# Gated attention, MLP and routed experts on one core: routing columns tile by tile, wide products in waits, a move in thirds, scatters before the block end

## The edit

- The routing columns are made one 128-row tile at a time, in five banks and six buffers, rather than three tiles at a time in two sets. ScalarE's `squares2` and `inverse2` of unit 0 stand between other tiles than before, and its `squares` of unit 1 stand before the copy of the finished columns. The wait for that copy moves from the start of the slots to the first `turn_keys`.
- `warm(n)` issues `n` products of 384 columns whose result nobody reads: after each tile of routing columns, and at several places of slot 0. Eight such products stand at the start of the expert block.
- The fourth pair is moved in three parts, each for queries and keys together, as soon as its part is made: 12 DMAs for 8.
- The last three scatters run in the first block and not in the second; the wait for the row stores moves to GpSimd in the second block.
- In the expert block the first products of `up` wait for `x_high` alone, and `x_low` of the first expert comes before `w2_low`.

```diff
--- before.py
+++ after.py
@@ -134,7 +134,7 @@
         empty = gsb[:].rearrange("p n t -> p (n t)")[:, 0:ROW]
         stages = [t.rearrange("p (k f) -> p k f", k=KC) for t in (x1[:].rearrange("p c e -> p (c e)"), vt[:, 1].rearrange("p c e -> p (c e)"),
                                                                   qk2[:, 1, 0, 0:KC * F1 // 4], qk2[:, 1, 1, 0:KC * F1 // 4])]
-        wt = [[asb[:, 0], asb[:, 1], ysb[:]], [bsb[:, 0], bsb[:, 1], att[:, 0].rearrange("p a t -> p (a t)")[:, 0:DM]]]
+        wt = [asb[:, 0], asb[:, 1], bsb[:, 0], bsb[:, 1], ysb[:], att[:, 0].rearrange("p a t -> p (a t)")[:, 0:DM]]
         minus = sb("minus", [P, P], F32R)
         ps = ctx.enter_context(nc.psum_tensor("ps", [P, 8, 512], F32))
 
@@ -149,7 +149,7 @@
 
         UP_A, UP_B, DOWN, SC, UB, KT = 0, 1, 2, 5, 6, 7
         Y, XT = SC, SC
-        WT, WR = (0, 3), 6
+        WT, WR = 5, KT
 
         block = ctx.enter_context(nc.Block())
         L = slice(0, LANES)
@@ -215,11 +215,11 @@
                     sp.wait_ge(s["re_free"], GRP * (u - 1))
                 load_dense(gre[:, par], are_t, u, s["ld_re"][par])
 
-            def move_pair(t, name):
+            def move_part(t, par, i):
 
                 for v in range(2):
                     p = HOFF * v
-                    sp.dma_start(t[p:p + D, PAIR3], t[p + D:p + HOFF, 0:DC]).then_inc(name, 16)
+                    sp.dma_start(t[p + i:p + D:GRP, par, :, PAIR3], t[p + D:p + HOFF, par, :, PARTS[i]]).then_inc(s["moved"], 16)
 
             def move_totals(u):
                 sp.wait_ge(s["gg_made"], u + 1)
@@ -229,12 +229,11 @@
                                  gg[p + D:p + HOFF, 0:GRP].rearrange("p a x c -> p (a x c)")).then_inc(s["gg_moved"], 16)
 
             def move_last_pair(u, par):
-                sp.wait_ge(s["k_made"], 2 * GRP * (u + 1))
-                move_pair(qk2[:, par, 1], s["moved"])
-                move_pair(gim[:, par, 1], s["moved"])
-                sp.wait_ge(s["q_made"], 2 * GRP * (u + 1))
-                move_pair(qk2[:, par, 0], s["moved"])
-                move_pair(gim[:, par, 0], s["moved"])
+                for i in range(GRP):
+                    sp.wait_ge(s["k_made"], 2 * GRP * u + 2 * i + 2)
+                    sp.wait_ge(s["q_made"], 2 * GRP * u + 2 * i + 2)
+                    move_part(qk2, par, i)
+                    move_part(gim, par, i)
 
             def load_part(n):
                 if n >= len(stages):
@@ -262,7 +261,7 @@
             sp.wait_ge(s["pads_ready"], 2)
             move_totals(0)
             move_last_pair(0, 0)
-            sp.wait_ge(s["w_turned"], 12)
+            sp.wait_ge(s["wt_turned"], NF1)
             load_keys(1, 1)
             load_queries(1, 1)
 
@@ -313,8 +312,6 @@
                     move_last_pair(u + 1, 1 - par)
 
             slots_of(slot, NU)(sp)
-            for t in range(CU):
-                sp.wait_ge(s["st_out"][t], 16 * NU)
             sp.wait_ge(s["st_init"], 16 * (TILE // P))
 
 
@@ -370,6 +367,12 @@
                     g = pr * CU + j
                     return t[p, g * CH:(g + 1) * CH]
 
+                def warm(n):
+
+                    if static and u == 0:
+                        for i in range(n):
+                            pe.matmul(ps[:, DOWN + i % CU, 0:TG], wah[:, i % KC, 0:P], wah[:, i % KC, 0:TG], start=True, stop=True)
+
                 def scores(j):
 
                     if j == 0:
@@ -381,22 +384,27 @@
                             pe.wait_ge(s["q_made"], 2 * GRP * u + 2 * pr + 2)
                             pe.wait_ge(s["k_made"], 2 * GRP * u + 2 * pr + 2)
                         if j == 0 and pr == GRP:
-                            pe.wait_ge(s["moved"], 128 * (u + 1))
+                            pe.wait_ge(s["moved"], 64 * GRP * (u + 1))
                         for c, (kf, qf) in enumerate(((k, q), (ki, qi))):
                             for v in range(2):
                                 mm = pe.matmul(ps[:, SC + v, pr * CH:(pr + 1) * CH], lanes(kf, pr, j, v),
                                                lanes(qf, pr, j, v), start=(c == 0), stop=(c == 1))
                                 if pr == PAIRS - 1 and c == 1:
                                     mm.then_inc(s["a_ready"], 1)
+                        if j == 0 and pr < GRP:
+                            warm((10, 10, 20)[pr])
 
                 def turn_keys(j, c):
 
                     if c == 1:
                         pe.wait_ge(s["kt_copied"], 6 * u + 2 * j + 1)
+                    elif static and u == 0 and j == 0:
+                        pe.wait_ge(s["wr_copied"], 1)
                     for pr in range(PAIRS):
                         mm = pe.transpose(ps[:, KT, pr * LANES:(pr + 1) * LANES], lanes((k, ki)[c], pr, j),
                                           con[:LANES, C_ID:C_ID + LANES])
                     mm.then_inc(s["kt_ready"], 1)
+                    warm(3)
 
                 def adds(j):
 
@@ -423,6 +431,7 @@
                                                zst[:LANES, c, pr], start=False,
                                                stop=(c == 1 and pr == PAIRS - 1), skip_group_check=True)
                     mm.then_inc(s["y_ready"], 1)
+                    warm(4)
 
                 def turn_values(j):
 
@@ -430,6 +439,7 @@
                     for c in range(KC):
                         mm = pe.transpose(ps[:, XT, c * P:(c + 1) * P], ysb[:, c * P:(c + 1) * P], ident)
                     mm.then_inc(s["xt_ready"], 1)
+                    warm(8)
 
                 def ranks(batch):
 
@@ -510,39 +520,43 @@
                     mm = pe.matmul(rest, minus[:], wh[:, c, cols], start=False, stop=True)
                 mm.then_inc(s["w_turned"], 1)
 
-            def turn_out(n):
-
-                bank = WT[n % 2]
-                pe.wait_ge(s["ld_part"][n % len(stages)], 16 * (n // len(stages) + 1))
-                if n == 8:
+            def turn_out(f):
+
+                n = 8 + f // KC
+                if f % KC == 0:
+                    pe.wait_ge(s["ld_part"][n % len(stages)], 16 * (n // len(stages) + 1))
+                if f == 0:
                     pe.wait_ge(s["w_split"], 8)
-                if n >= 10:
-                    pe.wait_ge(s["wt_copied"], KC * (n - 9))
-                for k in range(KC):
-                    for c in range(KC):
-                        mm = pe.transpose(ps[:, bank + k, c * P:(c + 1) * P], stages[n % len(stages)][:, k, c * P:(c + 1) * P], ident)
-                mm.then_inc(s["w_turned"], 1)
-
-            def out_logits(n):
-
-                pe.wait_ge(s["wt_copied"], KC * (n - 7))
-                for k in range(KC):
-                    f = KC * (n - 8) + k
-                    for c in range(KC):
-                        mm = pe.matmul(ps[:, WR, f * (E + 1):(f + 1) * (E + 1)], wt[n % 2][k][:, c * P:(c + 1) * P], wr[:, c],
-                                       start=(c == 0), stop=(c == KC - 1))
+                if f >= WT:
+                    pe.wait_ge(s["wt_copied"], f - WT + 1)
+                for c in range(KC):
+                    mm = pe.transpose(ps[:, f % WT, c * P:(c + 1) * P], stages[n % len(stages)][:, f % KC, c * P:(c + 1) * P], ident)
+                mm.then_inc(s["wt_turned"], 1)
+
+            def out_logits(f):
+
+                pe.wait_ge(s["wt_copied"], f + 1)
+                for c in range(KC):
+                    mm = pe.matmul(ps[:, WR, f * (E + 1):(f + 1) * (E + 1)], wt[f % len(wt)][:, c * P:(c + 1) * P], wr[:, c],
+                                   start=(c == 0), stop=(c == KC - 1))
                 mm.then_inc(s["wr_made"], 1)
+
+            def warm(n):
+
+                for i in range(n):
+                    pe.matmul(ps[:, SC, 0:TG], wah[:, i % KC, 0:P], wah[:, i % KC, 0:TG], start=True, stop=True)
 
             pe.wait_ge(s["ld_const"], 16)
             for n in range(8):
                 rest_of_weights(n)
             pe.wait_ge(s["ld_w"], 16)
-            for n in range(8, 12):
-                turn_out(n)
-                if n > 8:
-                    out_logits(n - 1)
-            out_logits(11)
-            pe.wait_ge(s["wr_copied"], 1)
+            for f in range(WT):
+                turn_out(f)
+            for f in range(NF1):
+                out_logits(f)
+                if f + WT < NF1:
+                    turn_out(f + WT)
+                warm(3)
             slots_of(slot, NU)(pe)
 
 
@@ -757,13 +771,13 @@
                 cols = slice(n % 4 * (F1 // 4), (n % 4 + 1) * (F1 // 4))
                 act.copy((wal, wbl)[n // 4][:, :, cols], ps[:, n % 2 * KC:(n % 2 + 1) * KC, 0:F1 // 4]).then_inc(s["w_split"], 1)
 
-            def turned_out(n):
-
-                act.wait_ge(s["w_turned"], n + 1)
-                if n >= 10:
-                    act.wait_ge(s["wr_made"], n - 9)
-                for k in range(KC):
-                    act.copy(wt[n % 2][k], ps[:, WT[n % 2] + k, 0:DM]).then_inc(s["wt_copied"], 1)
+            def turned_out(first, last):
+
```

(57 more changed lines are left out.)

## The computation

```python
def _attn_ref(q, k, v, a_re, a_im):              # (4, 8, 768, 48) each
    mag = np.sqrt(a_re * a_re + a_im * a_im)
    scale = np.minimum(mag, 0.999) / (mag + 1e-06)
    a_re_n, a_im_n = (a_re * scale, a_im * scale)
    for t in range(S):
        ar, ai = (a_re_n[:, :, t, :, None], a_im_n[:, :, t, :, None])
        new_re = ar * S_re - ai * S_im
        new_im = ar * S_im + ai * S_re
        kv = np.einsum('bhd,bhe->bhde', k[:, :, t], v[:, :, t])
        S_re, S_im = (new_re + kv, new_im)
        y[:, :, t] = np.einsum('bhd,bhde->bhe', q[:, :, t], S_re)

def _moe_ref(x, w_a, w_b, w_out):                # 3072 x 384, d_ff 1536
    a = x @ w_a
    b = x @ w_b
    return (a * b @ w_out).astype(np.float32)

def _moe2_ref(x, w_skip, w_gate, w1, w2):        # 8 experts, 384 -> 1024 -> 384
    do_compute = x @ w_skip > 0
    logits = x[do_compute] @ w_gate
    e_idx = np.argmax(logits, axis=1)
    gate_w = softmax(logits)[np.arange(len(logits)), e_idx]
    for e in range(E):
        h = np.maximum(xc[e_idx == e] @ w1[e], 0.0)
        y[e_idx == e] = gate_w[e_idx == e, None] * (h @ w2[e])
    out[do_compute] = xc + y
```

## Baseline

| quantity | value |
| --- | --- |
| time, median of 3 | 987.08 us |
| time of the profiled execution | 989.99 us |
| its span | 988.2 us |
| mean granted TensorE clock | 0.943 of full |
| PE (matmul) busy | 906.8 us (92%) |
| DVE (VectorE) busy | 677.9 us (69%) |
| ACT (ScalarE) busy | 377.8 us (38%) |
| POOL (GpSimd) busy | 145.5 us (15%) |
| DMA | 100.58 MB |

### One profiled run, no edit

The page is one execution under the profiler, slowest core; times in us unless marked ns, Lnnn a source line. Parts: engine busy times, 40 slices in busy tenths (PEclk is TensorE's granted clock), DMA queues, the critical chain, the costliest instruction groups (busy, mean ns, idle before and its releaser), DMA issues. The chain is left out here.

```text
span 988.2 us, 15646 instructions
## 1 busy us (share of the span) xinstructions
PE 906.8 (92%) x5620; PEld 793.0 (80%) x5620; DVE 677.9 (69%) x1421; ACT 377.8 (38%) x841; POOL 145.5 (15%) x142
## 2 busy tenths in 40 slices
PE   1976899999999999999999999999999992999997
PEld 0675788888888788888878888888888881999997
DVE  5967589779778967878797788779431104686671
ACT  5743025414522452453245235414222223454550
POOL 1000002101210210120111012102101454001101
PEclk9955579999999999999999999999999996999999
DMA  9808142143206122520612072001223624666640
GB/s 240 236 6 219 35 103 61 28 88 106 59 22 161 41 48 56 138 67 18 138 63 57 18 167 65 25 17 61 60 72 125 219 71 146 215 204 229 207 154 26
DMA packets 58388, 100.58 MB, mean 102 GB/s; under 512 B 8422, under 2 KB 50040, under 8 KB 58304
## 3 DMA queue, kind: packets, MB, share of 16 engines
q1 hardware_dynamic: 42064, 76.29, 28.2%
q10 hardware_dynamic: 13680, 18.68, 6.5%
q0 software_dynamic: 2560, 4.51, 1.2%
HBM read 82.32 MB, written 15.77 MB: 99 GB/s over the span
## 5 line engine op out<-in xcount | busy, mean ns | idle before, releaser
L362 PE MATMUL ps<-s_wo,s_gsb 128*128 128x393 f32 x576 | 205.0, 494 | 0.0
L1207 POOL TENSOR_TENSOR s_gsb<-s_asb,s_bsb 128x384 f32<-128x384 f32 x96 | 102.3, 1066 | 691.8 <-ACT s_bsb L625 691.8
L362 PEld LDWEIGHTS ps<-s_wo,s_gsb 128*128 128x128 f32 x576 | 106.3, 190 | 56.0 <-POOL s_gsb L1207 0.3
L346 PE MATMUL ps<-s_xh,s_wah 128*128 128x384 f32 x288 | 85.6, 406 | 2.3 <-DVE s_xl L1092 1.2
L625 ACT COPY s_asb<-ps 128x384 f32<-128x384 f32 x96 | 45.7, 476 | 96.3 <-PE ps L346 95.0
L346 PE MATMUL ps<-s_xh,s_wbh 128*128 128x384 f32 x288 | 69.9, 351 | 4.1 <-ACT s_bsb L625 3.7
L1085 DVE TENSOR_TENSOR s_att<-ps,con 128x512 f32<-128x512 f32 x48 | 30.9, 686 | 59.3 <-PE ps L387 59.3
L625 ACT COPY s_bsb<-ps 128x384 f32<-128x384 f32 x96 | 45.5, 474 | 58.1 <-PE ps L346 58.1
L346 PEld LDWEIGHTS ps<-s_xh,s_wah 128*128 128x128 f32 x288 | 50.8, 191 | 20.4 <-ACT s_asb L625 3.6
L346 PE MATMUL ps<-s_xh,s_wbl 128*128 128x384 f32 x288 | 66.3, 339 | 0.0
L346 PE MATMUL ps<-s_xl,s_wah 128*128 128x384 f32 x288 | 66.3, 338 | 0.0
(11 more groups left out here) (235 smaller groups left out, 1953.4 us busy)
## 6 DMA issues: line engine op xcount, KB each, us to landing
s_wo<-in_w_out ACTq DMA_DIRECT2D x95, 192.0 KB, 2.4
s_tp<-in_w SPq DMA_DIRECT2D x8, 1536.0 KB, 6.4
s_gim<-in_w SPq DMA_DIRECT2D x8, 1536.0 KB, 7.1
s_vt<-in_v_t SPq DMA_DIRECT2D x8, 576.0 KB, 6.4
out_rows<-s_x SPq DMA_DIRECT2D x21, 192.0 KB, 4.0
s_gim<-in_aim_t SPq DMA_DIRECT2D x16, 216.0 KB, 3.3
s_gre<-in_are_t SPq DMA_DIRECT2D x16, 216.0 KB, 4.4
s_qk<-in_k_t SPq DMA_DIRECT2D x16, 216.0 KB, 3.9
```

The source lines that it names most:

```text
L346: mm = pe.matmul(ps[:, bank, 0:TG], w_[:, c, f * P:(f + 1) * P], x_[:, of, c], start=(i == 0), stop=(i == len(products) - 1))
L362: mm = pe.matmul(ps[:, DOWN + t, 0:ROW_OUT], gsb[:, n % 2, t * P:(t + 1) * P], wo[:, f % WO_BUFS], start=(f == 0), stop=(f == NF1 - 1))
L1207: pool.tensor_tensor(gsb[:, x % 2], asb[:, x % 2], bsb[:, x % 2], ALU.mult).then_inc(s["g_ready"], 1)
```

## Expected

The prediction took dense TensorE at full clock to bound the kernel from slot 1 to the experts, untouched by the change. Elsewhere 6.5 + 2 + 12 + 1 = 21.5 us gained, so 966 us, range 957 to 979.

## Measured

The kernel now needs 1.4% less time.

The change takes 973.06 us (median of 4 runs, 971.18 to 975.43) against 987.16 us before (4 runs, 985.4 to 988.15): a ratio of 0.986, 95% interval 0.9834 to 0.9887, or 14.1 us less. The forecast was 966 us, with 957 to 979 as its range.

A forecast was written before the change was run, and what follows sets the result against it.

The forecast's parts named there:

- TensorE's clock in slot 0: Slot 0, 96 to 130 us: waits filled by wide products give full clock through most of it, 12 us gained.
- Earlier queries: Preparation: a ScalarE square no longer waits for TensorE, so unit 0's queries and keys come about 6.5 us earlier.
- Earlier fourth pair: Slot 0: only the last third left to move, some 4.5 us after the last query part for 6.5, 2 us gained.
- the sum: Whole kernel: 6.5 + 2 + 12 + 1 = 21.5 us gained, so about 966 us.
- The step that failed: Slot 0: idle products fill waits and are charged only if the clock stays at 1.2 GHz; no size otherwise.
- VectorE as a limit: Before slot 1: VectorE must finish preparing unit 1; only its 14 us of waiting can shrink, capping the clock term.
- The end: Expert block: scatters finish about 4 us earlier, weight splits start some 3 us later, faster first `up`; 1 us gained.
- The rival: Fillers too few or with holes, clock stays 1.2 GHz, 988 to 990 us; chances 0.06 within 0.3%, 0.05 slower.

## Review

### Why the prediction was right, and where 7 us stayed

**The main cause of the gain is TensorE's clock in slot 0.** Before, the granted clock was 0.50 (1.2 GHz) from about 50 to 138 us, but for some 3 us before 91, through waits and through dense stretches of transposes and 9-column products alike. With idle products of 384 columns in the waits, whose result nobody reads, it is near 1 for most of that time, and the stretch from the fourth pair's scores to slot 1 takes 82.7 us for 96.5, 13.8 less; the forecast had 12 for it. With all idle products taken out of the changed kernel it took 98.1 us, at 0.50 again up to the MLP products, and the kernel 980.93 us. With the idle products alone put into the kernel before it took 80.4 us, and the kernel 977.39 us. On the chip of both runs the kernel before took 989.66 us.

**Earlier queries (forecast 6.5 us): right.** VectorE's preparation waited for a square that ScalarE issued behind copies of TensorE's results. With the routing columns made tile by tile, and without idle products, the last part was made at 65.56 us for 72.10, 6.5 us earlier. In the profile of the change it is 4.3, as weight loads had landed late; counted from the first transposes for the routing columns it is 19.3 us for 27.0.

**Earlier fourth pair (forecast 2 us, from moving it in three parts): right in itself.** Its products start 4.2 us after the last part in place of 6.5, where TensorE is free to start them. With both terms, the kernel without idle products started the fourth pair 8.8 us earlier than before; the sum had 8.5.

**The step that failed: the idle products stood in the sum as free.** They were counted only as what fills waits, and at a cost only if the clock stayed low. But the same change took away most of the waits that they filled. The 40 products (10, 10 and 20) between the first scores take 7.6 us (1.94, 1.94 and 3.67 at full clock). In the kernel before those waits were 1.65, 2.50 and 5.19 us, 9.3 in all; in the changed kernel without idle products they were nothing, 0.33 and 2.90 us, 3.2 in all, both at half clock. TensorE then ran without a wait from the first transposes for the routing columns to the fourth pair's scores, 27.56 us in three kernels that differ in loads and moves. With 16 products (4, 4 and 8) for the 40 it took 24.07 us, and the kernel 967.01 us, 22.7 us less than before on that chip, where the changed kernel itself was not run. By the ratio to before it is 0.9764 for 0.986.

That these 22.7 us are near the 21.5 of the sum is in part luck. In that kernel's profile the fourth pair starts 9.0 us earlier than before (8.5 in the sum), from there to slot 1 it takes 14.9 us less (12), and at the experts it gains 0.1 (1), while slots 1 to 8 take 1.1 us more, which the sum had at nothing.

**Of what 24 products fewer gave, only a part is their own time.** On the same chip the changed kernel with the pair moved whole took 972.66 us, 5.7 us more than with 16 idle products and the pair moved in parts. Of the 2.8 us between their profiles at the fourth pair 1.5 are left at the second chunk's scores, which in the faster kernel wait 1.01 us for VectorE. At the first MLP product it is 4.1 us: at the third chunk both wait 2.2 us, and the clock fell in the slower one and held in the faster one. It also held in the kernel before with all 40 put in, and fell with 16 and the pair moved whole, so no run shows that fewer idle products keep it. At the last logits the two are 3.6 us apart, at the end of the span 4.9; in between, in the expert block, TensorE's waits for expert rows were 2.7 us against 0.7. How the 7 us between forecast and result divide over these in the median run is open, as each kernel has one profile.

**The move in thirds was therefore worth nothing that can be seen here.** With the fourth pair moved whole the changed kernel took 972.66 us, a ratio of 0.983 (0.9807 to 0.9852) for 0.986 (0.9834 to 0.9887).

**VectorE as a limit: half right.** I had it cap the gain of the clock, as it must prepare unit 1 before slot 1. The chain of preparation did not reach that: its last query part for unit 1 ends at 150.8 us, slot 1's scores start at 158.7. It shows earlier, in two waits. Timeline of the changed kernel, TensorE's two longest waits in slot 0 and ScalarE ahead of the second:

```profile
...
100.18 0.67 PE L390 MATMUL ps<-s_qk 48*128 48x128 f32 x4 [2.24 <-DVE s_xl L1106]
...
126.60 0.52 ACT L609 ACTIVATE s_gre<-s_tp 128x384 f32<-128x384 f32 x1 [5.61 <-DVEq L941]
...
127.44 0.46 ACT L639 COPY s_bsb<-ps 128x384 f32<-128x384 f32 x1
...
127.95 1.33 PE L343 MATMUL ps<-s_xh,s_wbh 128*128 128x384 f32 x3 [2.38 <-ACT s_bsb L639]
...
```

The split of the second chunk stands behind preparation on VectorE, and ScalarE's copy of an MLP tile stands behind a square that waits 5.61 us for VectorE. In both holes the clock fell: the groups of scores behind the first take 0.65 us for 0.39, and the three MLP products behind the second 1.33 us for the 0.79 that they take after the same wait in the kernel with 16 idle products for the 40. There the clock fell a little later, and from these MLP products to slot 1 it took 30.9 us, in the change 30.7: the second hole is no part of the difference between the two.

**The end (forecast 1 us): 0.3 us in this profile.** From the last logits' copy to the second expert's transposes it takes 32.6 us for 32.9. The forecast had the scatters done 4 us earlier and the weight splits 3 us later, and that was near: the last scatter ends 10.3 us after that copy for 14.3 before, the weight splits start 12.9 after it for 9.0. What I had too low were the eight idle products in front of the transposes. They take 2.7 us at half clock; without them the stretch is 31.1 us, 1.8 us better than before, though the time of that kernel (969.95 us, ratio 0.9797, 0.9755 to 0.984) is not clear of the change's. Behind it TensorE waits 1.7 us for expert rows where it waited 0.6 before, and the whole change ends the span 14.6 us earlier.

**The rival** (the clock stays at 1.2 GHz and the time is 988 to 990 us) did not come true. With the clock at half speed in slot 0 up to the MLP products, but no idle products to pay for, the changed kernel took 980.93 us. What they would cost at that clock was not run.

### What to carry to other kernels

Price idle products as instructions of TensorE, at full clock, and compare them with the waits that are left after the rest of the change, not with those in the profile before it; a stretch without any wait in front of the first real product says that there are too many. When two parts of a change each pay alone (here 8.7 and 12.3 us) and together pay less, look for the engine that became dense in between. A transfer cut into earlier pieces only pays if its consumer is shown waiting for it. And when two kernels are compared by one profile each, look whether the clock fell in one of them behind a wait that both have, before the difference is put down to the edit.

### What the runs showed of the hardware

TensorE busy was not TensorE at full clock. Windows of the kernel before, in the routing columns (stretch, length, busy and count of PE, PEld, DVE, ACT and POOL, PEclk, DMA share, GB/s):

```profile
...
52.00:56.00 4.00, 4.00 (x21) 4.00 (x20) 1.12 (x2) 2.07 (x5) 0.00 (x0) 0.50 0.00 0
56.00:60.00 4.00, 4.00 (x22) 4.00 (x20) 0.12 (x1) 2.23 (x6) 0.00 (x0) 0.50 0.01 2
...
```

It is busy for all of 8 us with transposes and products of 9 columns, and the clock stays at 0.50. With three products of 384 columns after each tile, and that order unchanged, it was 1.00 there. The Trainium skill says of transposes, in "TensorE: Matmul & The Clock Gate", section "Part 4: PE-mode transpose", that they do not count as busy in the same way as products do; the trace agrees so far, but no run here tells the transposes from the 9-column products.

A hole in TensorE's work of the same length did not always cost the clock. At the third chunk's scores TensorE waits for VectorE in all six kernels with idle products in slot 0. In four of them half speed followed: after 2.24 us in the changed kernel, in the one with the pair moved whole and in the one without the experts' idle products, and after 2.22 us in the one with 16 for the 40 and the pair moved whole. In two full speed followed, after 2.22 us: in the kernel with 16 for the 40, and in the kernel before with idle products. From that point to the first MLP product it took 15.3 to 15.4 us in the four and 12.8 in the two. What decides was not settled. The Trainium skill, same page, section "What's actually happening", says that the number of slow products varies from run to run of one kernel. Each kernel here has one profile, so no run shows that for one kernel; the six profiles show only that nearly equal waits ended either way.

Two 576 KB loads of weights, both issued before 29 us, landed 8.2 and 7.4 us after their issue in the profiled run of the change and after 6.5 and 5.6 us before. The first transposes for the routing columns, which stand behind them, started at 48.43 us for 45.14. With differences of this size a ladder from one profile has to be read from a point behind the loads.
